# Second MLP of an attention and two-MLP kernel: up products by seven block products, down products token-major

**Profiler page.** The page is one execution under the profiler, slowest core; times in us unless marked ns, Lnnn a source line. Parts: engine busy times, 40 slices in busy tenths (PEclk is TensorE's granted clock), DMA queues, the critical chain, the costliest instruction groups (busy, mean ns, idle before and its releaser), DMA issues.

```text
span 709.2 us, 15854 instructions
## 1 busy us (share of the span) xinstructions
PE 685.4 (97%) x6545; PEld 607.8 (86%) x6546; DVE 316.4 (45%) x901; ACT 242.5 (34%) x598; POOL 143.7 (20%) x138
## 2 busy tenths in 40 slices
PE   7779899999999999999999999999999999999997
PEld 4567688878888888999999988888899999999997
DVE  3676335443543343211222221131577766667664
ACT  5566343434443133221222211111233434433443
POOL 0115300000000034213225301102022222222222
PEclk9999999999999999999999999999999999999999
DMA  9999454746531145325176754315241320322000
GB/s 321 378 354 360 167 191 168 233 126 243 163 113 58 66 136 177 107 86 178 60 178 196 220 148 139 105 60 177 78 138 63 96 64 33 97 64 95 33 33 32
DMA packets 84424, 101.71 MB, mean 143 GB/s; under 512 B 8832, under 2 KB 66432, under 8 KB 84352
## 3 DMA queue, kind: packets, MB, share of 16 engines
q1 hardware_dynamic: 83984, 100.17, 42.9%
q10 hardware_dynamic: 368, 0.52, 0.3%
HBM read 71.06 MB, written 29.62 MB: 142 GB/s over the span
## 4 chain that ended last, share of the span: by engine, by line
PE 91%; DMA 3%; issue 2%; ACT 2%; POOL 1%; DVE 1%; SPq 0%; ACTq 0%; DVEq 0%
PE u_ps L530 41%; PE y_ps L530 27%; PE s_ps L530 15%; PE t_ps L581 4%; DMA two<-in_kq 3%; PE o_ps L530 3%; POOL w_lo L1098 1%; ACT w_hi L1006 0%; PE u_ps L581 0%; POOL hb L1114 0%; ACT probs L972 0%; ACT y_sb L1053 0%; DVE conv_h L886 0%; ACT e_sb L951 0%; ACT gate_h L1038 0%
## 5 line engine op out<-in xcount | busy, mean ns | idle before, releaser
L869 DVE SCALAR_TENSOR_TENSOR hb<-u_ps,hb 128x384 fp32r<-128x384 f32 (+1 forms) x48 | 28.9, 602 | 174.5 <-ACT hb L1016 174.5
L530 PE MATMUL u_ps<-xc,w_hi 128*128 128x274 f32 x512 | 100.2, 290 | 0.0
L886 DVE SCALAR_TENSOR_TENSOR conv_h<-relu_h,conv_sb,conv_h 128x272 f32<-128x272 f32 x128 | 88.8, 694 | 4.6
L530 PE MATMUL u_ps<-xn,w_hi 128*128 128x256 f32 x448 | 86.1, 290 | 4.6 <-POOL w_lo L1098 4.6
L1114 POOL TENSOR_TENSOR hb<-gated,hb 128x272 fp32r<-128x272 f32 x64 | 54.8, 857 | 156.0 <-ACT hb L1046 156.0
L1016 ACT ACTIVATE hb<-u_ps 128x384 fp32r<-128x384 f32 (+1 forms) x48 | 25.3, 528 | 174.2 <-PE u_ps L530 174.2
L530 PEld LDWEIGHTS u_ps<-xc,w_hi 128*128 128x128 f32 x512 | 81.5, 190 | 0.2
L1098 POOL TENSOR_TENSOR w_lo<-w_raw,w_hi 128x512 fp32r<-128x512 f32 x44 | 56.2, 1299 | 124.7 <-ACT w_hi L1006 124.6
L530 PEld LDWEIGHTS u_ps<-xn,w_hi 128*128 128x128 f32 x448 | 70.8, 191 | 8.4 <-POOL w_lo L1098 5.4
L530 PE MATMUL u_ps<-xc,w_lo 128*128 128x274 f32 x256 | 74.5, 291 | 0.0
L530 PE MATMUL u_ps<-xb,w_hi 128*128 128x384 f32 (+1 forms) x256 | 72.2, 363 | 0.0
(11 more groups left out here) (108 smaller groups left out, 1351.5 us busy)
## 6 DMA issues: line engine op xcount, KB each, us to landing
vv<-in_vx SPq DMA_DIRECT2D x16, 1300.0 KB, 9.3
w_raw<-in_wall SPq DMA_DIRECT2D x22, 512.0 KB, 4.1
two<-in_kq SPq DMA_DIRECT2D x15, 704.0 KB, 8.1
xc<-y_parts SPq DMA_DIRECT2D x8, 1092.0 KB, 6.3
y_parts<-yT SPq DMA_DIRECT2D x16, 512.0 KB, 4.0
xn_parts<-xn SPq DMA_DIRECT2D x14, 512.0 KB, 5.1
xb<-xn_parts SPq DMA_DIRECT2D x14, 512.0 KB, 6.8
y_first<-y_sb SPq DMA_DIRECT2D x17, 256.0 KB, 4.6
```

The lines of the kernel that those rows point to most:

```text
L530: return nc.tensor.matmul(out, lhsT, rhs, start=start, stop=stop)
L869: v.scalar_tensor_tensor(out=lo, in0=u_ps[n % 2][:, 0:width], scalar=0.0, in1=hi.bitcast(f32), op0=ALU.max, op1=ALU.subtract).then_inc(hlo ...
L886: v.scalar_tensor_tensor(out=cv, in0=h[:, n:CN + n], scalar=conv_sb[:, f, n:n + 1], in1=cv, op0=ALU.mult, op1=ALU.add).then_inc(cv_ok, 1)
```

**Starting point.**

- median of 3 runs: 711.48 us (710.81 to 712.5)
- the profiled execution: 711.05 us, span 709.2 us
- TensorE busy: 685.4 us (97% of the span)
- TensorE weight loads: 607.8 us (86%)
- VectorE / ScalarE / GpSimd busy: 316.4 / 242.5 / 143.7 us
- first up matmul of the second MLP: starts at 502.7 us

**Reference program.**

```python
def reference(**kwargs):
    ...
    attn_out = _attn_ref(**attn_kwargs)
    B, H, S, D = attn_out.shape
    x = np.ascontiguousarray(attn_out.transpose(0, 2, 1, 3)).reshape(B, S, H * D)
    x = _moe_ref(x=x, **moe_kwargs)
    return _moe2_ref(x=x, **moe2_kwargs)

def _moe2_ref(x, w_in, conv_w, w_out):
    ...
    h = np.maximum(x @ w_in, 0.0)
    ...
    for k in range(K):
        conv_out += conv_w[k][None, None, :] * hp[:, k:k + S, :]
    gate = 1.0 / (1.0 + np.exp(-conv_out))
    return (h * gate @ w_out).astype(np.float32)
```

**Change tried.** The up product of a batch and of a pair of hidden feature blocks is seen as a product of 2 by 2 blocks (two halves of d_model by two feature blocks; two halves of d_model by two halves of the positions) and is made by Strassen's scheme in Winograd's form: seven products of blocks, each 6 matmuls of 272 positions, whose results are added up. The sums of the weight blocks and of the input blocks are made beforehand, each rounded to a high and a low part. VectorE adds the products up into rows of a whole batch (544 positions); relu, taps, sigmoid, gate product and both parts then go over rows of 544. ScalarE makes the first tap, VectorE the low part. The down products have the tokens on the output's partitions: for each of 4 tiles of 128 tokens of a batch, 6 matmuls of 512 columns per pair. The 32 global positions of each batch are kept by GpSimd and go through the down products once for all batches, as one tile. Y tiles are stored in one part, not in two; the output is not transposed any more. The second MLP now has 16 turns (z), one for each batch and pair, each with 42 up matmuls and 24 down matmuls of the turn two before. The first tap, which was VectorE's, the sums of blocks and the last Y tiles lie in the loops below. Not shown: the weight loads, the sums of the weight blocks, which are made in the first MLP's last chunks, and the buffers.

```diff
...
+A11, A12, S1, S2, S3, S4, A22 = range(7)
+B11, T2, B21, T1, T3, T4, B22 = range(7)
...
+            def product(q, bank, a, b):
+                bi, p = divmod(q, PAIRS)
+                if p == 0:
+                    pe.wait_ge(xlo_ok, 7 * bi + b + 1)
+                x = xc[bi % 2]
+                for k in range(2):
+                    for n, (w, part) in enumerate(((ws_hi, 0), (ws_hi, 1), (ws_lo, 0))):
+                        last = mm(bank[:, 0:CN], w[p][:, a, P * k:P * (k + 1)], x[:, b, part, CN * k:CN * (k + 1)],
+                                  k == 0 and n == 0, k == 1 and n == 2)
+                last.then_inc(prod_ok, 1)
...
+            def products_1_6_2(q):
...
+                    pe.wait_ge(part_ok, 4 * (q - 1) + 3)
+                product(q, o_one, A11, B11)
+                if q > 0:
+                    pe.wait_ge(part_ok, 4 * (q - 1) + 4)
+                product(q, u_ps[0], S2, T2)
+                product(q, u_ps[1], A12, B21)
...
+            def products_5_7(q):
+                pe.wait_ge(p1_ok, q + 1)
+                product(q, o_one, S1, T1)
+                pe.wait_ge(part_ok, 4 * q + 1)
+                product(q, u_ps[0], S3, T3)
+            def products_4_3(q):
+                product(q, u_ps[1], A22, T4)
+                pe.wait_ge(part_ok, 4 * q + 2)
+                product(q, u_ps[0], S4, B22)
+            def down_part(bank, p, h, cols, start, stop):
+                for i in range(2):
+                    for n, (part, w) in enumerate(((0, w_hi), (1, w_hi), (0, w_lo))):
+                        last = mm(bank, h[:, i, part, cols], w[HALF + p][:, DM * i:DM * (i + 1)],
+                                  start and i == 0 and n == 0, stop and i == 1 and n == 2)
...
+            def down_c(q, tiles):
+                bi, p = divmod(q, PAIRS)
+                pe.wait_ge(clo_ok, 2 * (q + 1))
...
+                    down_part(yb[j], p, hc[q % 2], slice(SG + P * j, SG + P * (j + 1)),
+                              p == 0, p == PAIRS - 1).then_inc(cdn_ok, 1)
...
+            def down_globals(pairs):
+                pe.wait_ge(hg_ok, QUADS - PAIRS + pairs[-1] + 1)
+                if pairs[0] == 0:
+                    pe.wait_ge(thi_ok, len(T_SEQ))
+                for p in pairs:
+                    last = down_part(t_one[:, :], p, hg[:, 2 * p:2 * p + 2, :, :], slice(0, P),
+                                     p == 0, p == PAIRS - 1)
+                last.then_inc(cdn_ok, 1)
...
+            for z in range(QUADS + 2):
+                if z < QUADS:
+                    products_1_6_2(z)
+                if z == 0:
+                    extra_transposes(ys[0])
+                    extra_transposes(ys[1])
+                if z == QUADS + 1:
+                    down_globals((0, 1, 2))
+                if z >= 2:
+                    down_c(z - 2, (0,))
+                if z < QUADS:
+                    products_5_7(z)
+                if z == 0:
+                    extra_transposes(ys[2])
+                    extra_transposes(ys[3])
+                if z >= 2:
+                    down_c(z - 2, (1, 2))
+                if z < QUADS:
+                    products_4_3(z)
+                if z >= 2:
+                    down_c(z - 2, (3,))
+            down_globals((3,))
...
+            def x_low(b, i):
+                dve.wait_ge(xhi_ok, 7 * b + i + 1)
+                v.tensor_tensor(xc[b % 2][:, i, 1, :].rearrange("p (k c) -> p k c", k=2), x_source(i),
+                                xc[b % 2][:, i, 0, :].bitcast(f32).rearrange("p (k c) -> p k c", k=2),
+                                ALU.subtract).then_inc(xlo_ok, 1)
...
+            def parts_11_and_u2(q):
+                h = 3 * CN + 2 * CROW * (q % 2)
+                dve.wait_ge(prod_ok, 7 * q + 3)
+                dve.wait_ge(p1_ok, q + 1)
+                v.tensor_tensor(apart(rows[:, U2:U2 + CN], h + 1 - U2), u_two[:, :, 0:CN],
...
+            def part_u3(q):
+                dve.wait_ge(prod_ok, 7 * q + 5)
+                dve.wait_ge(part_ok, 4 * q + 1)
+                v.tensor_tensor(rows[:, U3:U3 + CN], u_two[:, 0, 0:CN], rows[:, U2:U2 + CN],
+                                ALU.add).then_inc(part_ok, 1)
+            def parts_22_and_u4(q):
+                h = 3 * CN + 2 * CROW * (q % 2)
+                dve.wait_ge(part_ok, 4 * q + 2)
+                v.tensor_tensor(apart(rows[:, U4:U4 + CN], h + CROW + 1 + CN - U4),
+                                o_one[:, 0:CN].unsqueeze(1).to_broadcast([P, 2, CN]),
+                                apart(rows[:, U2:U2 + CN], U3 - U2), ALU.add).then_inc(part_ok, 1)
+            def parts_12_and_21(q):
+                h = 3 * CN + 2 * CROW * (q % 2)
+                dve.wait_ge(prod_ok, 7 * q + 7)
+                dve.wait_ge(part_ok, 4 * q + 3)
+                v.tensor_tensor(apart(rows[:, h + 1 + CN:h + 1 + 2 * CN], CROW - CN), u_two[:, :, 0:CN],
+                                apart(rows[:, U4:U4 + CN], U3 - U4), ALU.add).then_inc(part_ok, 1)
+            def taps(q, i):
+                f, done = 2 * (q % PAIRS) + 1 - i, 2 * q + i
...
+            def gate(q, i):
+                dve.wait_ge(gate_ok, 2 * q + i + 1)
+                v.tensor_tensor(cv[:, 1 - i, :], h_row[q % 2][:, 1 - i, 1:S + 1], cv[:, 1 - i, :],
                                 ALU.mult).then_inc(gtd_ok, 1)
+            def low_g(q, i):
+                dve.wait_ge(chi_ok, 2 * q + i + 1)
+                v.tensor_tensor(hc[q % 2][:, 1 - i, 1, :], cv[:, 1 - i, :], hc[q % 2][:, 1 - i, 0, :].bitcast(f32),
+                                ALU.subtract).then_inc(clo_ok, 1)
...
+            for z in range(QUADS + 1):
+                b, r = z // PAIRS + 1, z % PAIRS
+                prepare = []
+                if b < BATCH:
+                    prepare = [[(y_sum, 0), (y_sum, 1)], [(y_sum, 2), (y_sum, 3), (x_low, 0)],
+                               [(x_low, 1), (x_low, 2), (x_low, 3)], [(x_low, 4), (x_low, 5), (x_low, 6)]][r]
+                if z > 0:
+                    taps(z - 1, 0)
+                if z < QUADS:
+                    parts_11_and_u2(z)
+                if z > 0:
+                    taps(z - 1, 1)
+                    gate(z - 1, 0)
+                if len(prepare) > 2:
+                    prepare[0][0](b, prepare[0][1])
+                if z < QUADS:
+                    part_u3(z)
+                    parts_22_and_u4(z)
+                if z > 0:
+                    gate(z - 1, 1)
+                    low_g(z - 1, 0)
+                    low_g(z - 1, 1)
+                if prepare:
+                    prepare[-2][0](b, prepare[-2][1])
+                if z < QUADS:
+                    parts_12_and_21(z)
+                if prepare:
+                    prepare[-1][0](b, prepare[-1][1])
...
+            def p1(q):
+                act.wait_ge(prod_ok, 7 * q + 1)
...
+                nc.scalar.copy(p1_sb[:, :], o_one[:, 0:CN]).then_inc(p1_ok, 1)
...
+            def relu(q, i):
+                f, row = 2 * (q % PAIRS) + 1 - i, h_row[q % 2][:, 1 - i, :]
+                if q == 0:
+                    act.wait_ge(pad_ok, 1)
+                act.wait_ge(part_ok, 4 * q + 4)
+                nc.scalar.activation(row[:, 1:1 + S], row[:, 1:1 + S], ACT.Relu).then_inc(relu_ok, 1)
+                if q > 0:
+                    act.wait_ge(clo_ok, 2 * (q - 1) + i + 1)
+                act.wait_ge(relu_ok, 2 * q + i + 1)
+                nc.scalar.mul(cv[:, 1 - i, :], row[:, 0:S], conv_sb[:, f, 0:1]).then_inc(tap_ok, 1)
...
+            for z in range(QUADS + 3):
+                b, r = z // PAIRS + 1, z % PAIRS
+                done, last = divmod(z - 2, PAIRS)
+                if z < QUADS:
+                    p1(z)
+                if 0 < z <= QUADS:
+                    relu(z - 1, 1)
+                if z == 0:
+                    for use in ys:
+                        extra_high(use)
+                if 0 < z <= QUADS:
+                    sigmoid(z - 1, 0)
+                if z >= 2 and last == 0 and done > 0:
+                    read_y(done - 1, 3)
+                if 0 < z <= QUADS:
+                    sigmoid(z - 1, 1)
+                    high_g(z - 1, 0)
+                if 0 < z <= QUADS:
+                    high_g(z - 1, 1)
+                if b < BATCH:
+                    for i in ((), (0, 1, 2), (3, 4), (5, 6))[r]:
+                        x_high(b, i)
+                if z >= 2 and last == PAIRS - 1:
+                    for j in range(3):
+                        read_y(done, j)
+                if z < QUADS:
+                    relu(z, 0)
+            read_globals()
...
+            def keep_globals(q):
+                b, p = divmod(q, PAIRS)
+                pool.wait_ge(clo_ok, 2 * (q + 1))
+                if q == 0:
+                    pool.wait_ge(dn_ok, DN[N1 + N2])
+                g.tensor_copy(hg[:, 2 * p:2 * p + 2, :, SG * b:SG * (b + 1)],
+                              hc[q % 2][:, :, :, 0:SG].bitcast(f32)).then_inc(hg_ok, 1)
...
```

(273 more changed lines are left out.)

152 lines of the change are left out of this document (66 added, 86 removed).

**After the run.** New time over old: 1.0096, so slower.

The changed kernel takes 718.2 us (717.87 to 719.34, 4 runs) against 711.69 us for the kernel before beside it: the ratio is 1.0096, with a 95% interval of 1.0079 to 1.0113. It is slower by about 1%. The forecast was 692 us.

The account below looks back on a forecast made before the run. VectorE was taken to bound the second MLP at 10.9 us a turn: from 503 us, 13 us for two first turns, 153 for fourteen, 15 for last down products and globals, 5 for copies and stores; span end near 689, time 692 us (683 to 705).

Parts of the forecast that it names:

- TensorE's saving: Second MLP's up and down matmuls: 172 us together against 195 us before, so TensorE alone would give 22 us back.
- VectorE sets the pace: Second MLP's turns: VectorE's 9.8 us of work plus about 1 us wait, 10.9 us a turn, against TensorE's 10.5 us.
- the sums and low parts of the next input: VectorE's work in a second MLP turn: input sums put at 1.2 us a turn on average.
- The first turns: Start of the second MLP, from 503 us: two first turns without down products, 13 us.
- The way to a slower end that was named: VectorE's taps stay disturbed, 1.4 us at 544; its turn takes 13 us, the time about 722 us; slower had chance 0.06.

**Why the prediction was wrong.**

The change was forecast to make the kernel faster, 692 us from 711.5; it made it slower, 718.2 us.

**TensorE's saving: right, and a third too large.** The forecast took 172 us of matmuls for 195 us, a gain of 22 us. The changed kernel has 16 turns, one for each batch and pair of feature blocks. In the kernel before, the four units that make up a batch and pair take 4 x 3.05 = 12.2 us (3.05 us are 24 matmuls of 127 ns); a turn of the changed kernel takes 10.8 us. Sixteen turns give back 22 us, but the extra tile of global tokens costs 5.5 us at the end, so about 16.7 us are left. The up products were sized right (85 us forecast, 16 x 42 x 0.125 = 84 us). The down products were put at 87 us, as "cheaper by the column", and take 95 us (16 turns of 5.6 us and 5.5 us): they have as many columns as before, and a column costs about the same. The 214 ns for 512 columns came from a stretch that also holds 36 matmuls of 384 columns and 24 transposes. Matmuls of one turn of the changed kernel (start, busy time):

```profile
541.80 0.41 PE L584 MATMUL u_ps<-xc,ws_hi 128*128 128x272 f32 x2
...
542.18 0.41 PE L584 MATMUL u_ps<-xc,ws_hi 128*128 128x272 f32 x2
...
542.55 0.62 PE L584 MATMUL y_ps<-w_hi,hc 128*128 128x512 f32 x2
...
543.25 0.62 PE L584 MATMUL y_ps<-w_hi,hc 128*128 128x512 f32 x2
```

Three matmuls lie between two of these lines of one kind: 0.375 us for 272 columns, 125 ns each, and 0.70 us for 512 columns, 233 ns each: 0.46 ns a column in both.

**VectorE sets the pace: wrong, though the number held.** The forecast gave a turn 10.9 us and named VectorE. Turns without waits take 10.8 us, and TensorE sets them: 42 x 0.125 + 24 x 0.233 = 10.8 us. The last batch shows it, since VectorE has no next input to prepare there and its turns are no shorter: from 656 to 676 us TensorE was busy for all 20.0 us, VectorE for 15.5. That the number held is luck: the forecast had TensorE's turn at 10.5 us, too short, and put VectorE's 10.9 in its place. VectorE's sizes were right: the taps were put at 0.79 us and the two-input operations at 0.71. Only the sums and low parts of the next input were put too low, at 1.2 us a turn: they are 11 operations of 0.72 us in each of three batches, 1.5 us a turn. From 530 to 690 us of the changed kernel (count, busy time, mean ns, idle time before):

```profile
L1056 DVE SCALAR_TENSOR_TENSOR cv<-rows,conv_sb,cv 128x544 f32<-128x544 f32 x58 | 45.4, 783 | 21.5 <-ACT cv L1275 20.4
...
L1062 DVE TENSOR_TENSOR cv<-rows,cv 128x544 f32<-128x544 f32 x29 | 20.8, 718 | 0.0
```

**The first turns: this is the step that failed.** The forecast said "From 503 us: two first turns without down products, 13 us". That is little more than the time of their 84 matmuls, 10.7 us by 127 ns: the forecast put the waits there at next to nothing. They began at 509.3 us and took 24.1 us, and the third took 14.8 us. Start and first two turns alone are 17 us of the 27 us by which the span missed 689 us. Three things were not seen. First, the first MLP's last down products (2.7 us) now come ahead of the first product, and they waited 2.7 us more because ScalarE stood in its order behind a weight load. Secondly, a load of the next batch's input was issued behind stores that it has nothing to do with, and VectorE met it in its order ahead of a sum that TensorE needed: TensorE stood for 6.2 us. Thirdly, with no down products to run in between, TensorE waits for the chain of sums, relu and taps; the third turn's wait of 2.3 us still lies ahead of its first down products.

**The main cause of the slower kernel** is these waits in the second MLP's first three turns, which ate the 16.7 us that the matmuls saved. From 503.7 us, where TensorE began to wait for the first MLP's last hidden tile, to 548.2 us, the start of the fourth turn, are 44.5 us, and TensorE had about 25 us of work (2.7 us of last down products, three turns of products at 5.2 us, 1.4 us of transposes, one turn of down products at 5.6 us). Of the 19 us between, 14 us are waits, and matmuls at the lower clock are in the rest. The same window, and the start of the second MLP in the kernel before (TensorE's busy time stands behind the comma):

```profile
503.70:548.20 44.50, 30.40 (x179) 27.71 (x179) 26.24 (x44) 20.50 (x32) 6.44 (x6) 0.88 0.18 59
...
502.00:520.00 18.00, 15.76 (x113) 14.71 (x112) 12.49 (x25) 7.41 (x17) 1.81 (x3) 1.00 0.42 138
```

The kernel before stood still for 2.2 us there, so 17 of the 19 us are new: as much as the matmuls saved. Two later turns (6 and 10), in which ScalarE's reads of a finished batch's output stand behind work for the next batch's input, took 14.7 and 12.7 us and not 10.8, another 5.9 us. That, and 1 us ahead of 502 us, is the 7.0 us by which the span grew. The runs bear it out. With the load of batch 1 alone moved ahead of the stores the changed kernel took 711.98 us and not 718.2, as much as the kernel before (712.02 us beside it). With two weight splits moved behind the first MLP alone it took 714.22 us, and with ScalarE's output reads moved ahead of the next input's work alone 714.61 us. With all three it took 706.13 us, a ratio to the kernel before of 0.9923 (0.9906 to 0.9941): without these waits the change is the gain that it was forecast to be, though a smaller one.

**The way to a slower end that was named was not the one that came.** It had the taps stay disturbed by GpSimd, at 1.4 us for 544 positions, and the time at 722 us; they took 0.78 us, so that the measured 718.2 us lies near it by chance.

**What stays open.** With the load, the weight splits and the output reads all moved, the kernel is still 14 us above the forecast. By its turns, the first two take 19.8 us and not 13, and the third 15.0 us and not 10.9, with TensorE waiting for VectorE's sums; they start at 504.8 us and not 503, and turns 6 and 10 take 11.7 us each. Which part of the chain over VectorE would have to go was not tried.

**What to carry to other kernels.**

A saving in every turn is counted against the turns at the ends of the loop, where nothing covers the chain: write down for each in-order engine and queue what stands ahead of the operation that the bottleneck waits for, loads of the next batch above all. A load that depends on nothing near it belongs ahead of stores that do, and work for later belongs behind work for now. A rate is taken from a run of matmuls of one shape, not from a window that mixes shapes.

**What the runs showed of the hardware.**

Matmuls of 512 columns cost 233 ns in the second MLP (228 ns in its tile of global tokens: six in 1.37 us) and 227 ns in the first (three in 0.68 us), all at the full clock. What makes the difference was not tried.

The clock did not fall by the length of a wait alone. In the changed kernel the down products behind a wait of 2.7 us ran at the full clock:

```profile
506.50:509.30 2.80, 2.80 (x12) 2.32 (x13) 1.84 (x3) 0.78 (x1) 2.80 (x4) 1.00 0.03 6
```

With the load moved ahead of the stores, the same down products behind a wait of 2.4 us took 4.4 us instead of 2.9, and the mean clock was 0.55:

```profile
506.20:510.00 3.80, 3.80 (x11) 2.94 (x10) 2.08 (x3) 0.19 (x1) 3.25 (x3) 0.55 0.10 39
```

Nor did it take a long one. In the changed kernel the clock fell in turn 6, behind two waits of 0.9 and 1.0 us (mean 0.88 from 580.9 to 595.7 us); with the load moved, the same turn with as much idle time kept the full clock (1.00 from 575.4 to 588.6 us) and was 1.5 us shorter.

VectorE's taps are slow while GpSimd works. With all three edits GpSimd split weights from 514.2 to 520.7 us, during the first taps, and two of these took 3.05 us where two later ones take 1.6. A sum in between that reads one of its two inputs from PSUM took 0.71 us, no longer than elsewhere:

```profile
516.47 3.05 DVE L1057 SCALAR_TENSOR_TENSOR cv<-rows,conv_sb,cv 128x544 f32<-128x544 f32 x2 [0.38 <-ACT cv L1276]
519.44 0.71 DVE L1027 TENSOR_TENSOR rows<-u_ps,p_sb 128x544 f32<-128x544 f32 x1
...
530.40 1.61 DVE L1057 SCALAR_TENSOR_TENSOR cv<-rows,conv_sb,cv 128x544 f32<-128x544 f32 x2 [1.77 <-ACT cv L1276]
```

The Trainium skill, "GPSIMD Engine Reference", section 1, says that GpSimd shares its SBUF interfaces with VectorE and that they collide where VectorE's instruction has two SBUF inputs; a tap has two, and these lines agree. The mean of 697 ns against a shortest of 500 ns in the kernel before, where GpSimd made the low parts, fits this; no run took GpSimd's work away there.
